# Order of the down products in a fused attention, MoE and MLP kernel: row by row instead of three rows side by side

### What does this kernel compute?

```python
attn = softmax(where(mask, scores + bias, -1e9)) @ v      # 4 x 8 heads, 576 x 64, window 128
x = attn as (2304, 512)
P = sinkhorn(x @ w_gate)                                   # 2304 x 8, eight rounds
out = zeros((2304, 512))
for e in range(8):                                         # w1 (512, 1024), w2 (1024, 512)
    h = np.maximum(x @ w1[e], 0.0)
    out += P[:, e:e+1] * (h @ w2[e])
h = out @ w_in                                             # (512, 2048)
g = h * np.cos(h)
return g @ w_out                                           # (2048, 512)
```

### What was edited?

`down_rows` now runs all four chunks of row 0, then of row 1, and so on. The matmuls, their operands and the banks are the same ones; their order, the place of the waits for `h_ok`, and the place of `down` (which tells DVE that a row is complete) and `turn_row` differ. The wait for all eight chunks ahead of row 5's first products is gone, as row 3 has waited for them.

```diff
             def down_rows(u, p, turn_after=None, after_first=None):
                 pe.wait_ge(w2_ok, FC * (u + 1))
                 for j, order in enumerate(((0, 2, 1, 3), (2, 3, 0, 1))):
-                    for fs in (order[:-1], order[-1:]):
-                        for n in range(SUB):
-                            ns = slice(n * PART, (n + 1) * PART)
-                            if j == 1 and n == SUB - 1:
-                                pe.wait_ge(h_ok, NH * p + NH)
-                            for f in fs:
-                                if n == 0:
-                                    pe.wait_ge(h_ok, NH * p + FC * j + order.index(f) + 1)
-                                for s, (h, w) in enumerate(((h_hi, 0), (h_hi, 1), (h_lo, 0))):
-                                    last = nc.tensor.matmul(bank[Y_BANK[SUB * j + n]][:, :], h[:, j, f, ns],
-                                                            w2[:, w, f, :], start=(f == order[0] and s == 0),
-                                                            stop=(f == order[-1] and s == 2))
-                            if f == order[-1]:
-                                last.then_inc(down, 1)
-                            elif j == 1 and turn_after is not None:
-                                turn_row(turn_after + n, bank[0] if n != 1 else bank[4],
-                                         turn_after + 1 if n == 2 else 0)
+                    for n in range(SUB):
+                        ns = slice(n * PART, (n + 1) * PART)
+                        for f in order:
+                            if n == 0:
+                                pe.wait_ge(h_ok, NH * p + FC * j + order.index(f) + 1)
+                            for s, (h, w) in enumerate(((h_hi, 0), (h_hi, 1), (h_lo, 0))):
+                                last = nc.tensor.matmul(bank[Y_BANK[SUB * j + n]][:, :], h[:, j, f, ns],
+                                                        w2[:, w, f, :], start=(f == order[0] and s == 0),
+                                                        stop=(f == order[-1] and s == 2))
+                        last.then_inc(down, 1)
+                        if j == 1 and turn_after is not None:
+                            turn_row(turn_after + n, bank[0] if n != 1 else bank[4], turn_after + 1 if n == 2 else 0)
                     if j == 0 and after_first is not None:
                         after_first()
```

### Where does the old version spend its time?

How to read it: one execution, slowest core, us unless ns; L and a number is a source line. 1 busy time by engine, 2 the same in 40 slices (tenths; PEclk the granted TensorE clock), 3 DMA queues, 4 the chain that set the end, 5 groups by cost and what they waited for, 6 DMA issues and landing times.

```text
span 2102.4 us, 32941 instructions
## 1 busy us (share of the span) xinstructions
PE 2073.7 (99%) x11016; PEld 1870.7 (89%) x11016; DVE 979.2 (47%) x2024; ACT 686.6 (33%) x1535; POOL 739.6 (35%) x703
## 2 busy tenths in 40 slices
PE   8989999999999999999999999999999999999999
PEld 7878988899989989989998998998999898998998
DVE  4543245555334344334433434433443337666666
ACT  4643122222122222212212222222221345655655
POOL 7486432313142221304222230323223299414210
PEclk9979799999999999999999999999999999999999
DMA  3347564455465455446445545645544668746544
GB/s 114 109 149 277 195 245 188 168 230 203 158 243 202 179 202 229 173 181 249 172 186 226 219 160 205 243 154 206 229 193 163 257 247 322 279 164 236 208 157 163
DMA packets 99146, 424.97 MB, mean 202 GB/s; under 512 B 28432, under 2 KB 28432, under 8 KB 93968
## 3 DMA queue, kind: packets, MB, share of 16 engines
q1 hardware_dynamic: 99088, 424.20, 52.8%
HBM read 386.42 MB, written 37.75 MB: 202 GB/s over the span
## 4 chain that ended last, share of the span: by engine, by line
PE 96%; DVE 2%; issue 1%; POOL 1%; ACT 0%; DMA 0%; SPq 0%; DVEq 0%; ACTq 0%; POOLq 0%
PE bank L671 32%; PE bank L688 30%; PE mix_bank L688 15%; PE mix_bank L671 9%; PE mix_bank L614 3%; PE bank L595 2%; PE bank L575 2%; PE bank L744 1%; DVE h_lo L1205 0%; PE bank L627 0%; PE bank L705 0%; POOL staged L477 0%; DVE h_turn L1191 0%; DMA k_raw<-in_kT 0%; DVE h_gate L1198 0%
## 5 line engine op out<-in xcount | busy, mean ns | idle before, releaser
L671 PE MATMUL bank<-ring,w 128*128 128x384 f32 x3960 | 724.2, 336 | 3.1 <-ACT h_turn L850 2.2
L671 PEld LDWEIGHTS bank<-ring,w 128*128 128x128 f32 x3960 | 693.1, 188 | 9.5 <-ACT h_turn L850 3.5
L688 PE MATMUL bank<-w,h_hi 128*128 128x512 f32 x1920 | 592.7, 390 | 0.0
L850 ACT ACTIVATE h_turn<-bank 128x384 f32<-128x384 f32 x360 | 176.5, 490 | 1051.3 <-PE bank L671 1050.1
L688 PEld LDWEIGHTS bank<-w,h_hi 128*128 128x128 f32 x1920 | 359.2, 188 | 72.8 <-DVE h_lo L1205 0.4
L688 PE MATMUL bank<-w,h_lo 128*128 128x512 f32 x960 | 374.8, 390 | 0.0
L688 PE MATMUL mix_bank<-w,h_hi 128*128 128x512 f32 x960 | 297.0, 391 | 1.3 <-DVE h_lo L1205 1.1
L428 POOL CAST w<-raw 128x512 fp32r<-128x512 f32 x80 | 51.6, 645 | 609.0 <-PE bank L671 609.0
L1111 DVE SCALAR_TENSOR_TENSOR h_lo<-bank,h_hi 128x384 fp32r<-128x384 f32 x288 | 159.6, 554 | 155.1 <-ACT h_hi L855 150.6
L671 PE MATMUL mix_bank<-ring,w 128*128 128x384 f32 x1080 | 216.5, 334 | 0.0
L688 PEld LDWEIGHTS mix_bank<-w,h_hi 128*128 128x128 f32 x960 | 179.1, 188 | 39.5 <-DVE h_lo L1205 3.0
(11 more groups left out here) (115 smaller groups left out, 1965.9 us busy)
## 6 DMA issues: line engine op xcount, KB each, us to landing
ring<-operands SPq DMA_DIRECT2D x420, 768.0 KB, 8.2
operands<-staged SPq DMA_DIRECT2D x42, 768.0 KB, 4.4
raw<-in_wA SPq DMA_DIRECT2D x20, 1024.0 KB, 10.5
raw<-in_wB SPq DMA_DIRECT2D x20, 1024.0 KB, 6.5
k_raw<-in_kT SPq DMA_DIRECT2D x16, 288.0 KB, 3.3
q_raw<-in_qT SPq DMA_DIRECT2D x16, 288.0 KB, 4.8
out<-y SPq DMA_DIRECT2D x18, 256.0 KB, 2.4
vv<-in_v SPq DMA_DIRECT2D x32, 128.0 KB, 2.4
```

What stands on the lines that cost most here:

```text
L671: last = nc.tensor.matmul(bank[4 * f + PRODUCT_BANK[i]][:, 0:TOK], w1[:, i, w, c, fs], ring[:, i, x, c, :], start=(c == 0 and s == 0 and i ...
L688: last = nc.tensor.matmul(bank[Y_BANK[SUB * j + n]][:, :], h[:, j, f, ns], w2[:, w, f, :], start=(f == order[0] and s == 0), stop=(f == or ...
L850: nc.scalar.activation(h_turn[:, j, f, :], bank[src][:, 0:TOK], ACT.Copy, scale=scale).then_inc(kept, 1)
```

### What were the times without the change?

| what | value |
| --- | --- |
| time, median of 3 runs | 2106.84 us (2106.59 to 2108.33) |
| profiled execution, its own time | 2104.21 us |
| its span in the profile | 2102.4 us |
| PE busy | 2073.7 us, 99% of the span |
| DVE / ACT / POOL busy | 47% / 33% / 35% |
| mean granted TensorE clock | 0.987 |
| chain that ended last | PE 96%, DVE 2%, issue 1% |
| PE and its weight loads waiting for the low parts made at L1205 (MLP) | 1.1 + 3.0 + 0.4 us |

### Faster or slower?

Change in run time: +0.67%.

The changed kernel is slower: 2117.54 us, the median of 20 runs, beside 2105.14 us of the kernel before in as many runs. The ratio is 1.0067, with a 95% interval of 1.0047 to 1.0088: 10 to 19 us, about 14. The runs of both kernels are spread over some 19 us.

The account below looks back on a forecast made before the run. PE, busy for 99% of the span, was taken to bound the kernel. 2106.8 us + 22 (MLP waits for chunk 3) + 3 (waits for ACT's copy) gave about 2132 us, between 2123 and 2141; slower 96%.

Parts of the forecast that it names:

- In the MoE periods this costs nothing: 48 MoE periods: chunk 3's low part ends at 1015.70, before the down part starts at 1017.15; no cost.
- In the twelve MLP periods PE waits for chunk 3: MLP down parts: tenth matmul due 2.08 us after the start, low part later; about 1.85 us each, 22 us in all.
- The handing over and the restart cost 0.3 us: MLP down parts: handing over and restart of an empty pipe put at 0.3 us, on top of 1.54 us waiting.
- A second wait, for the last low part, hardly comes: MLP, row 3: last low part ends 11.16 us after the start, needed at 12.1 us; a second wait hardly comes.
- Three waits of 0.9 us for ACT's copy of the third transposed row: Last MoE unit's three periods: next up product writes the same bank, waits some 0.9 us for ACT's copy; 3 us in all.
- DVE with slack from a delayed PE might reach chunk 3 sooner: MLP: DVE reaches chunk 3 about 1.5 us sooner after each down start, leaving 2109 us; "the same" given 3%.
- the two terms, 22 and 3 us: 22 us: twelve MLP waits for chunk 3's low part; 3 us: last MoE unit's waits for ACT's copy.

### Why was the prediction right in kind and wrong in size?

The main cause of the slowdown: in the MLP periods PE reaches the fourth hidden chunk (k = 3) of its first row after 9 matmuls, 2.08 us after the down part's start, in place of 27, and the DVE finishes this chunk's low part only 2.92 us (seven periods), 3.6 us (three) or 3.2 and 4.2 us (the first two) after that start. PE stands idle in each of the twelve periods, and the MLP takes 396.3 us in place of 380.4. With the new order in the first half of the MLP's down parts alone the MLP took 394.7 us; with it in the MoE alone 381.5 us; and with chunk 3 needed after 18 matmuls, by two rows side by side and the third alone, 380.8 us. Over the last three of the four MLP units, where the granted clock was 1.00 in each of these runs, the figures are 282.0 us before, 292.6 with the whole change, 292.9 with the first half alone, 284.2 with the second half alone, and 282.0 with the MoE alone and with the need after 18 matmuls. The cause is shown, and not only argued.

Point by point:

- "In the MoE periods this costs nothing": right. Chunk 3's low part ends over a microsecond before the down part starts, a period is 30.95 us long before and after (a few early ones up to 33.0, in both), and with the new order in the MoE alone, transposes aside, no MoE period grew by more than 0.05 us.
- "In the twelve MLP periods PE waits for chunk 3": right as a mechanism. The wait was put at 1.85 us for each, 22 us in all, and this is the term that was mis-sized. By the growth of the down parts it measured 1.01 to 1.05 us in seven periods whose low part ends at 2.92 us, 1.7 us in the three third periods, and 1.5 and 2.7 us in the first two, in which a second wait has a share. Together that is 16.6 us; the up parts gave back 0.7, so the MLP stretch grew by 15.9 us where 22 were forecast. The step that failed is the sample: the one period that was read before the prediction was the third of its unit, and its 3.62 us was taken for all twelve. A glance at two more periods of the same trace would have shown 2.92 us, for which the same sum gives 2.92 - 2.08 + 0.3 = 1.1 us a period, 0.7 us less in each of seven, and a time of 2127 us, still over the measured one.
- "The handing over and the restart cost 0.3 us": a little high, and a guess, as no row read before the change gives it. With the low part's end at 2.92 us and the tenth matmul due at 2.08 the down part grew by 1.03 us where the data was 0.84 us late, so 0.2 us go to the hand-over and the empty pipe.
- Why the third period is late: GpSimd converts the next unit's first weights in it, and DVE's low part of chunk 1, whose two inputs both lie in SBUF, took 1.24 us in place of 0.56 beside a GpSimd instruction; everything behind it came 0.7 us later. With that GpSimd work cut to one column in 256, which leaves the weights stale, the low part of chunk 3 ended at 2.92 us in these periods too. The last unit, which has no weights left to convert, shows 2.92 us in its third period without any experiment. The Trainium skill says in "SBUF — State Buffer", section "Who interferes with whom", that a DVE instruction with two SBUF inputs contends with a GpSimd instruction that reads SBUF; in the same page's section "Summary: rules for kernel authors" it says that the second one to issue blocks fully until the first finishes. By that rule the trace agrees: the low part started 0.47 us after GpSimd's subtraction had begun and ended 0.42 us after the subtraction's end, while the neighbouring DVE instructions with one input in PSUM kept their 0.55 us. The low part that started at 1907.53, 0.02 us ahead of a GpSimd cast, kept its 0.55 us, and there the cast took 1.00 us in place of 0.61.
- "A second wait, for the last low part, hardly comes": right for ten of the twelve periods, with waits of 0.9 and 1.8 us in the first two (where the kernel before had one of 1.1 us). The new order in the second half alone cost 6.4 us, yet both halves cost 15.9 and not 14.2 + 6.4: the first wait moves the second need back.
- "Three waits of 0.9 us for ACT's copy of the third transposed row": right. The three down parts grew by 0.82, 0.81 and 0.88 us; 0.4 us of it came back, as the next up part's first transposed row no longer had to wait for DVE, so 2.15 us stayed.
- "DVE with slack from a delayed PE might reach chunk 3 sooner", the strongest way to no change: it didn't happen. The low part ends 2.92 us after the down part's start before and after, since DVE is not behind when a period's work begins: in the up part it still stood idle for 0.65 us until an up product was ready, in before and in after.
- The total: forecast 2132 us with a range from 2123 us, which is +25 us; measured 2117.5 us, +14 us by the ratio (10 to 19 by its interval) and +19.0 us between the two profiles. In the traces the two terms, 22 and 3 us, came to 15.9 and 2.15 us, 7 us of the miss. The base, 2106.8 us of three runs where twenty gave 2105.1, makes 1.7 us. The rest, 6 us, goes with how the runs fell: the highest group of each kernel, eleven runs of before with a median of 2106.5 us and ten of after with 2122.9, lies 16.4 us apart, but six of after's twenty runs fell in its lowest group (2104.8 to 2109.1 us) and only two of before's (2089.2 and 2090.9).

### What carries over to other kernels?

Where an order of work on TensorE is changed, list for each input of it when it is needed and when it is ready, both from the start of the stage; here a need that moved from 27 matmuls to 18 was free and one that moved to 9 cost 1.0 to 1.7 us in ten of twelve periods. Two such needs in one chain needn't add: in the periods where they cost 1.7 and 1.1 us alone, both together cost 1.7. Read the ready time in several periods of each kind, a unit's first, middle and last ones, before it is multiplied: periods that look alike in the code differ by what another engine does beside them. And where a buffer is reused right behind the stage, keep some matmuls between the last write to it and the next one, so that the copy out of it stays hidden.

### What did the runs show of the hardware?

The same code up to the MLP reached the first MLP product at 1722.0 us in the profile of before, at 1715.0 us with two rows side by side in the MLP, and at 1707.2 us with the second half of the MLP changed alone. The difference lies in the attention stage: from the first down part of the MoE (at 238.1, 231.2 and 223.3 us) to the MLP the three take 1483.9 us each. A part of it is the clock that PE is granted. Of before and then of that third kernel, a stretch in the attention:

```profile
120.00:140.00 20.00, 19.75 (x121) 17.31 (x123) 6.71 (x31) 7.92 (x22) 17.82 (x15) 0.60 0.48 152
```

```profile
120.00:140.00 20.00, 19.29 (x183) 16.32 (x181) 10.94 (x52) 12.12 (x34) 19.12 (x17) 1.00 0.55 169
```

With the granted clock at 0.60 on average, so mostly at the lower level of 1.2 GHz, PE got through 121 matmuls, with it at 1.00, the upper level of 2.4 GHz, through 183. At 183 in 20 us the 62 matmuls are some 7 us, an estimate. Ahead of it PE had been busy for 13.1 and 13.5 of the 20 us from 100 on, much the same, and had been granted 0.80 and 0.74. So the same code may or may not lose the clock here. The third kernel was ahead before that as well, at a granted clock that reads 1.00 in both:

```profile
20.00:40.00 20.00, 20.00 (x135) 16.76 (x136) 7.22 (x35) 8.08 (x21) 17.73 (x20) 1.00 0.17 45
```

```profile
20.00:40.00 20.00, 19.29 (x188) 16.49 (x185) 10.93 (x52) 11.90 (x31) 19.07 (x21) 1.00 0.33 89
```

With 69 and 83 matmuls in the first 20 us that makes 204 and 271 by 40 us, by the same pace another 7 us. What decides between the courses in the attention stays open.

In the profile of the changed kernel the new waits of 0.7 to 2.0 us in the MLP cost no clock: it is 1.00 over the whole stretch. With the new order in the first half of the MLP's down parts alone it did fall, once. Its first MLP down part has a wait of 1.97 us, and 1.1 us after it the granted clock was at the lower level, for a little over 3 us:

```profile
1727.79 0.74 PE L712 MATMUL bank<-w,h_hi 128*128 128x512 f32 x2 [1.97 <-DVE h_lo L1224]
```

```profile
1729.00:1732.00 3.00, 3.00 (x8) 2.35 (x8) 2.32 (x5) 1.93 (x5) 2.86 (x3) 0.50 1.03 427
```

The same came behind a wait of 1.14 us with the new order in the MoE alone, and behind one of 1.78 us in the changed kernel with a light GpSimd. A wait of 2.0 us in the changed kernel had no such fall behind it, and neither had one of 1.1 us in before. What decides this stays open too.
